# State products of a gated linear attention, head by head in four quarters of the array

## The diff under test

The state is kept head by head: rows 0 to 39 hold one head of a column block, rows 64 to 103 another, so that the state has 4 x 41 columns. A unit's state products become 16 matmuls of 64 x 64 weights by 41 columns where there were 8 of 64 x 80 by 82, and its carried products 16 of 40 x 64 by 41 where there were 8 of 80 x 64 by 82; weights are 64 wide where only 40 are a head's, and `kw` gets a zeroed pad at its end. To have each head's product come out on its rows, the loads bring a second copy of half of the values (`vx_s`), and queries and decays padded to 128 rows. `Cm` and its GpSimd work are gone; the state has six slots instead. VectorE updates it with one multiplication and one addition in place of four fused operations, and a unit's two PSUM banks are read as one tensor, so that most pairs of VectorE operations on them become one.

```diff
@@ -36,9 +36,10 @@
 REM = DM - 2 * P
 SUB, SUBS = 64, 2
 SIDE = HEADS // 2
-PACK, GROUPS = 2, 4
+STATES = 6
 VD = HD + 1
-KVO = DM + HEADS * VD + DM
+KV = DM + HEADS * VD + SIDE * VD
+KVO = KV + DM
 LAG = 3
 RING = 4
 DEEP = 6
...
@@ -111,13 +112,11 @@
 
         qk_s = sb("qk_s", [P, BUFS, 2, SIDE, CHUNK])
         D = sb("D", [P, BUFS, SIDE, CHUNK])
-        eG_b = sb("eG_b", [P, BUFS, GROUPS, CHUNK])
+        eG_b = sb("eG_b", [P, BUFS, SIDE, CHUNK])
         kvo_s = sb("kvo_s", [P, BUFS, KVO])
-        qe = sb("qe", [P, BUFS, GROUPS, CHUNK])
-        kw = sb("kw", [P, 2, DM])
-        C = sb("C", [P, SUBS, GROUPS * PACK * VD])
-        Cm = sb("Cm", [P, 2, SUBS, GROUPS * PACK * VD])
-        own = sb("own", [P, PACK, VD])
+        qe = sb("qe", [P, BUFS, SIDE, CHUNK])
+        kw = sb("kw", [P, 2, DM + SUB - HD])
+        C = sb("C", [P, STATES, SIDE * VD])
         nrm = sb("nrm", [P, 2, HEADS])
         x1 = sb("x1", [P, 2, DM + REM])
         cols = sb("cols", [P, 2, CHUNKS * SUBS, BATCH * SIDE])
...
@@ -128,7 +127,8 @@
         q_s, k_s = qk_s[:, :, 0], qk_s[:, :, 1]
         kn_s = kvo_s[:, :, 0:DM].rearrange("p n (h d) -> p n h d", h=HEADS)
         v_s = kvo_s[:, :, DM:DM + HEADS * VD].rearrange("p n (u h d) -> p n u h d", u=SUBS, h=SIDE)
-        o_s = kvo_s[:, :, DM + HEADS * VD:KVO]
+        vx_s = kvo_s[:, :, DM + HEADS * VD:KV].rearrange("p n (u j d) -> p n u j d", u=SUBS, j=2)
+        o_s = kvo_s[:, :, KV:KVO]
         GH = BATCH * HEADS
 
         more_hi, more_lo = xT[:, 0, 0:DEEP - RING, :], xT[:, 0, DEEP - RING:2 * (DEEP - RING), :]
...
@@ -141,17 +141,17 @@
         later = x1[:, 0, 0:CHUNK]
         keep_subs = keep.rearrange("p c (u t) -> p (c u) t", u=SUBS)
         sel = x2[:, :, :].rearrange("p t d -> p (t d)")[:, 0:SIDE * CHUNK].rearrange("p (h t) -> p h t", h=SIDE)
-        pairs = x1[:, 1, 0:GROUPS * PACK * HD].rearrange("p (g n) -> p g n", g=GROUPS)
         ident_r = g_hi[:, 0, 0:P]
         i_all = stage_f[:, 2, :]
         keep_all = r_f[:, 0, :]
         m_s = [g_f[0:GH, 0, :], g_f[0:GH, 1, :]]
         G_s = [t_f[0:GH, 0, :], t_f[0:GH, 1, :]]
 
-        acc = [bank(f"acc{t}") for t in range(TILES)]
-        h_bank = [bank("h0"), bank("h1")]
-        s_bank = [bank("s0"), bank("s1")]
-        x_bank = bank("x")
+        acc_banks, h_banks, s_banks, x_banks = banks("acc", TILES), banks("h", 2), banks("s", 2), banks("x", 1)
+        acc = [acc_banks[:, t, :] for t in range(TILES)]
+        h_bank = [h_banks[:, k, :] for k in range(2)]
+        s_bank = [s_banks[:, k, :] for k in range(2)]
+        x_bank = x_banks[:, 0, :]
         ring_bank = h_bank + s_bank
 
         gates_in = sem("gates_in")
...
@@ -253,11 +252,18 @@
 
             return unit(b, c) - TILES + 1
 
-        ROWS = PACK * HD
-        OUT = GROUPS * PACK * VD
-
-        def group_cols(g):
-            return slice(PACK * VD * g, PACK * VD * (g + 1))
+        OUT = SUBS * SIDE * VD
+
+        def head_cols(h):
+            return slice(VD * h, VD * (h + 1))
+
+        def rows_of(e):
+
+            return slice(SUB * e, SUB * e + HD)
+
+        def state_slot(c, u):
+
+            return (SUBS * c + u) % STATES
 
         def side(g):
             return slice(SUB * g, SUB * (g + 1))
...
@@ -416,10 +422,10 @@
                     g = g_dram[c, bass.ds(b, 1), SIDE * e:SIDE * (e + 1)].rearrange("a h t -> a (h t)")
                     sp.dma_start(D[side(e), p, :, :].rearrange("p h t -> p (h t)"),
                                  g.to_broadcast([SUB, SIDE * CHUNK])).then_inc(done, 16)
-                for i in range(PACK):
-                    x = e_dram[c, bass.ds(b, 1), i::PACK]
-                    n = len(range(i, HEADS, PACK))
-                    sp.dma_start(eG_b[HD * i:HD * (i + 1), p, 0:n, :], x.to_broadcast([HD, n, CHUNK])).then_inc(done, 16)
+                for e in range(2):
+                    x = e_dram[c, bass.ds(b, 1), SIDE * e:SIDE * (e + 1)].rearrange("a h t -> a (h t)")
+                    sp.dma_start(eG_b[side(e), p, :, :].rearrange("p h t -> p (h t)"),
+                                 x.to_broadcast([SUB, SIDE * CHUNK])).then_inc(done, 16)
 
             def load_scores(u):
 
...
@@ -584,6 +590,9 @@
         def unit_banks(b, c):
             return (s_bank, h_bank, acc[0:2])[c] if first(b, c) else s_bank
 
+        def unit_pair(b, c):
+            return (s_banks, h_banks, acc_banks[:, 0:2, :])[c] if first(b, c) else s_banks
+
         def scale_bank(c):
             return (h_bank[0], acc[0], x_bank)[c]
 
...
@@ -627,31 +636,33 @@
                     pe.wait_ge(x1_done, unit(b, c))
                 pe.wait_ge(kvo_in[c % BUFS], unit_loaded(b, c))
                 if isinstance(b, int) and unit(b, c) == 0:
+                    pe.wait_ge(pad_done, 1)
                     pe.wait_ge(kw0_done, 1)
                 else:
                     pe.wait_ge(kw_done, unit(b, c))
                 for u in range(SUBS if c < CHUNKS - 1 else 1):
-                    for g in range(2):
+                    for j in range(2):
                         for e in range(2):
-                            k = (SIDE * u + PACK * g) * HD
-                            last = nc.tensor.matmul(unit_banks(b, c)[e][0:ROWS, group_cols(2 * u + g)],
-                                                    kw[side(e), c % 2, k:k + ROWS],
-                                                    v_s[side(e), c % BUFS, u, PACK * g:PACK * (g + 1), :].rearrange("p h d -> p (h d)"),
-                                                    start=True, stop=True)
+                            k = (SIDE * u + 2 * e + j) * HD
+                            for r in range(2):
+                                v = v_s[side(r), c % BUFS, u, 2 * r + j, :] if e == r else vx_s[side(r), c % BUFS, u, j, :]
+                                last = nc.tensor.matmul(unit_banks(b, c)[r][side(e), head_cols(2 * u + j)],
+                                                        kw[side(r), c % 2, k:k + SUB], v, start=True, stop=True)
                 last.then_inc(U_done, 1)
 
             def unit_carried(b, c):
 
                 pe.wait_ge(qe_done, unit(b, c) + 1)
-                pe.wait_ge(C_done, middle(b, c))
-                for g in range(GROUPS):
+                pe.wait_ge(F_done, middle(b, c))
+                for h in range(SIDE):
                     for u in range(SUBS):
                         if c == 0 and u == 0:
                             continue
-                        state = Cm[0:ROWS, (c - 1) % 2, 1, :] if u == 0 else Cm[0:ROWS, c % 2, 0, :]
-                        last = nc.tensor.matmul(unit_banks(b, c)[g // 2][side(u), OUT:OUT + 2 * PACK * VD][:, group_cols(g % 2)],
-                                                qe[0:ROWS, c % BUFS, g, side(u)], state[:, group_cols(g)], start=False, stop=True,
-                                                skip_group_check=True)
+                        state = C[:, state_slot(c, u - 1), head_cols(h)]
+                        for e in range(2):
+                            last = nc.tensor.matmul(unit_banks(b, c)[e][side(u), OUT:OUT + SIDE * VD][:, head_cols(h)],
+                                                    qe[rows_of(e), c % BUFS, h, side(u)], state[rows_of(e), :], start=False, stop=True,
+                                                    skip_group_check=True)
                 last.then_inc(O_done, 1)
 
             def unit_within(b, c):
...
@@ -719,7 +730,11 @@
                 for c in range(TILES * SUBS):
                     at, t = columns_at(k, half) + c * n, (half * TILES * SUBS + c) * SUB
                     for e in range(2):
-                        mine = ident[0:GH, 0:GH].rearrange("p (b e h) -> p e b h", b=BATCH, e=2)[:, e]
+                        eye = ident[0:GH, 0:GH]
+                        if k == 0:
+                            mine = eye.rearrange("p (b e h) -> p e b h", b=BATCH, e=2)[:, e]
+                        else:
+                            mine = eye.rearrange("p (b i r j) -> p r b i j", b=BATCH, i=2, r=2)[:, e]
                         last = nc.tensor.matmul(x_bank[side(e), at:at + n], x[:, t:t + SUB], mine, start=True, stop=True)
                 last.then_inc(cols_T, 1)
 
...
@@ -815,8 +830,8 @@
 
             def spread_scales(c):
 
-                for g in range(GROUPS):
-                    last = nc.tensor.matmul(scale_bank(c)[0:ROWS, g * CHUNK:(g + 1) * CHUNK], pairs[:, g, :],
+                for h in range(SIDE):
+                    last = nc.tensor.matmul(scale_bank(c)[:, h * CHUNK:(h + 1) * CHUNK], sel[:, h, :],
                                             keep_all[:, c * CHUNK:(c + 1) * CHUNK], start=True, stop=True)
                 last.then_inc(eG_spread, 1)
 
...
@@ -887,13 +901,13 @@
             def first_scales(c):
 
                 act.wait_ge(eG_spread, c + 1)
-                copy(eG_b[0:ROWS, c, :, :].rearrange("p g t -> p (g t)"), scale_bank(c)[0:ROWS, :]).then_inc(eG_done, 1)
```

(139 more changed lines are left out.)

## The computation

```python
def _attn_ref(q, k, v, i_gate, f_gate, o_gate):   # q, k, v: (4, 8, 768, 40), float32
    ...
    for t in range(S):
        m_new = np.maximum(f_gate[:, :, t] + m, i_gate[:, :, t])
        f_stab = np.exp(f_gate[:, :, t] + m - m_new)
        i_stab = np.exp(i_gate[:, :, t] - m_new)
        m = m_new
        C = f_stab[:, :, None, None] * C + i_stab[:, :, None, None] * np.einsum('bhd,bhe->bhde', vt, kt)
        n = f_stab[:, :, None] * n + i_stab[:, :, None] * kt
        h_tilde = np.einsum('bhde,bhe->bhd', C, qt)
        nq = np.einsum('bhd,bhd->bh', n, qt)[:, :, None]
        y[:, :, t] = sigmoid(o_gate[:, :, t]) * h_tilde / np.maximum(np.abs(nq), 1.0)

# x: 3072 tokens x 320; two MLPs, w_in 320 x 2048, w_out 2048 x 320
h = x @ w_in;  x = np.maximum(0.01 * h, h) @ w_out
h = x @ w2_in; out = (h * np.cos(h)) @ w2_out
```

## Baseline

| | before |
|---|---|
| median of 3 runs | 818.16 us |
| profiled execution, its own time | 818.53 us |
| its span | 816.8 us |
| PE busy | 805.9 us (99%), 6953 instructions |
| PE weight loads busy | 782.8 us (96%) |
| VectorE busy | 631.1 us (77%), 1371 instructions |
| ScalarE busy | 466.6 us (57%) |
| GpSimd busy | 347.2 us (43%), 350 instructions |
| chain that ended last, PE's share | 88% |
| granted TensorE clock | 9 tenths or more in every slice |
| DMA traffic in the first slice (20 us) | 288 GB/s |
| DMA traffic over the whole span | 86 GB/s |

### One profiled run, no edit

The page is one execution under the profiler, slowest core; times in us unless marked ns, Lnnn a source line. Parts: engine busy times, 40 slices in busy tenths (PEclk is TensorE's granted clock), DMA queues, the critical chain, the costliest instruction groups (busy, mean ns, idle before and its releaser), DMA issues.

```text
span 816.8 us, 18114 instructions
## 1 busy us (share of the span) xinstructions
PE 805.9 (99%) x6953; PEld 782.8 (96%) x6953; DVE 631.1 (77%) x1371; ACT 466.6 (57%) x1037; POOL 347.2 (43%) x350
## 2 busy tenths in 40 slices
PE   8999999999999999999999999999999999999998
PEld 6888999999999999999999999999999999999998
DVE  8889777776777777777644688888888888888896
ACT  5554433443434334434356777777777777777776
POOL 5877553333343534433126543343434343433332
PEclk9999999999999999999999999999999999999999
DMA  9776243323223333240034401210010202020000
GB/s 288 220 201 195 91 123 105 129 80 129 81 93 131 122 104 128 81 144 31 2 116 127 164 2 49 73 50 25 9 65 1 74 1 73 1 73 1 2 24 25
DMA packets 36952, 70.10 MB, mean 86 GB/s; under 512 B 3524, under 2 KB 24068, under 8 KB 36868
## 3 DMA queue, kind: packets, MB, share of 16 engines
q1 hardware_dynamic: 36820, 68.91, 25.9%
q10 hardware_dynamic: 48, 0.05, 0.0%
HBM read 56.95 MB, written 11.99 MB: 84 GB/s over the span
## 4 chain that ended last, share of the span: by engine, by line
PE 88%; DVE 5%; POOL 2%; ACT 1%; issue 1%; DMA 1%; SPq 0%; DVEq 0%; POOLq 0%; ACTq 0%
PE h L698 32%; PE acc L711 13%; PE acc L713 13%; PE acc L712 12%; PE s L698 10%; PE x L674 2%; PE s L637 2%; PE s L652 2%; DVE r_f L1300 2%; PE s L617 2%; PE s L667 1%; DVE r_f L1298 1%; DMA raw_in<-w1i 1%; DVE g_f L1308 0%; POOL w_in L1526 0%
## 5 line engine op out<-in xcount | busy, mean ns | idle before, releaser
L698 PE MATMUL h<-xT,w_in 128*128 128x384 f32 x1536 | 305.9, 341 | 1.4 <-DVE w_in L1364 0.9
L698 PEld LDWEIGHTS h<-xT,w_in 128*128 128x128 f32 x1536 | 266.3, 188 | 5.5 <-DVE w_in L1364 1.1
L871 ACT ACTIVATE t_f<-h 128x384 f32<-128x384 f32 x192 | 94.1, 490 | 280.7 <-PE h L698 280.6
L711 PE MATMUL acc<-w_out,g_hi 128*128 128x320 f32 x756 | 237.1, 314 | 0.7 <-POOL g_lo L1600 0.3
L713 PE MATMUL acc<-w_out,g_lo 128*128 128x320 f32 x756 | 233.6, 309 | 0.0
L712 PE MATMUL acc<-w_out,g_hi 128*128 128x320 f32 x756 | 232.3, 307 | 0.0
L1600 POOL TENSOR_TENSOR g_lo<-g_f,g_hi 128x384 fp32r<-128x384 f32 x123 | 125.9, 1024 | 204.0 <-ACT g_hi L871 204.0
L1288 DVE TENSOR_TENSOR g_f<-h,t_f 128x384 f32<-128x384 f32 x128 | 71.2, 556 | 107.9 <-ACT t_f L871 107.4
L711 PEld LDWEIGHTS acc<-w_out,g_hi 128*128 128x128 f32 x756 | 142.0, 188 | 2.0 <-issue 1.1
L712 PEld LDWEIGHTS acc<-w_out,g_hi 128*128 128x128 f32 x756 | 142.1, 188 | 0.0
L713 PEld LDWEIGHTS acc<-w_out,g_lo 128*128 128x128 f32 x756 | 141.8, 188 | 0.0
(11 more groups left out here) (160 smaller groups left out, 834.3 us busy)
## 6 DMA issues: line engine op xcount, KB each, us to landing
qk_s<-qk SPq DMA_DIRECT2D x24, 512.0 KB, 4.7
kvo_s<-kvo SPq DMA_DIRECT2D x24, 484.0 KB, 4.9
x_dram<-stage SPq DMA_DIRECT2D x8, 960.0 KB, 4.2
xT<-x_dram SPq DMA_DIRECT2D x8, 960.0 KB, 4.8
D<-g_dram SPq DMA_DIRECT2D x42, 128.0 KB
qe<-q SPq DMA_DIRECT2D x24, 160.0 KB, 3.2
out<-x SPq DMA_DIRECT2D x24, 160.0 KB, 1.8
eG_b<-e_dram SPq DMA_DIRECT2D x42, 80.0 KB
```

Source lines behind the costliest of these rows:

```text
L698: last = nc.tensor.matmul(bank[:, 0:BLOCK], w(a), x[:, k, :], start=(n == 0), stop=(n == 7))
L711: nc.tensor.matmul(acc[t][:, 0:DM], hi[:, r], w_out[:, 0, j, :], start=(j == 0), stop=False)
L871: copy = lambda o, i, **k: nc.scalar.activation(o, i, ACT.Copy, **k)
```

## A guess before measuring

The prediction took TensorE to bound the kernel nearly everywhere: 818.2 us less 8.1 us from shorter state and carried products, plus 0.3 us lost in the prologue, gives 810.4 us, range 807.5 to 814.0 us.

## On the chip

New time over old: 0.9936, so faster.

The changed kernel takes 814.04 us (median of 4, 813.5 to 815.29) where the kernel before, run beside it, takes 819.09 us: a ratio of 0.9936, interval 0.9916 to 0.9956. A second set gave 813.16 against 819.87 us, 0.9933 (0.9917 to 0.9949).

What follows compares the result with a forecast made beforehand.

Steps and rivals of the forecast that it cites:

- 8.1 us gained by TensorE's products: 22 full state and 22 full carried products, gaining 0.19 and 0.18 us each: 22 x 0.37 us.
- 0.3 us lost in the prologue: Ahead of the first MLP: some 0.7 us from VectorE and GpSimd against some 1 us from larger loads.
- TensorE's products decide, and VectorE's and GpSimd's savings lie beside the path: TensorE, busy 99%, sets the time nearly everywhere; VectorE's and GpSimd's savings between the first MLP's matmuls don't count.
- an existing product of that shape: The product within a sub-chunk, 64 x 64 weights by 41 columns in four quarters, taking 0.56 us before the change.
- 0.37 us were forecast: Gain for each unit: 0.18 us from the carried product and 0.19 us from the state product.
- the step that a shorter product makes the prologue shorter: The 8.1 us sum counted the products' gain everywhere, prologue included, with 0.3 us net lost there otherwise.
- The feared delay of the weights by larger loads: About 180 KB more for each of three units ahead of the first weights, about 1.9 us; some 1 us reaches the MLP.
- The danger named, that quarters would not overlap: State and carried products would take 1.45 us each, 32 us more, near 850 us; chance of slower by over 0.3%: 0.03.

Runs made afterwards that it cites:

- the repeat: The changed kernel run and traced once more, nothing altered, to see its spread: 813.16 us.
- the first trace: The first profiled execution of the changed kernel, nothing altered; its own time 815.29 us.
- the quick order: The changed kernel's own order of carried matmuls, neighbours in different quarters of the array; the changed kernel takes 814.04 us.

## Review

### Why the prediction was right, and which term was off

The prediction was 810.4 us, 7.8 us less than before, from 8.1 us gained by TensorE's products and 0.3 us lost in the prologue. Measured were 814.04 against 819.09 us, 5.1 us less, and 6.7 us less in a second set of runs. The 814.04 us stand at the very top of the stated range (807.5 to 814.0 us); by its ratio, 0.9936, on the 818.16 us from which the prediction started, the kernel would take 812.9 us.

**TensorE's products decide, and VectorE's and GpSimd's savings lie beside the path: right.** TensorE was busy 99% of the span before and 98% after. With every part of VectorE's saving undone the kernel took 814.1 us, the same. GpSimd's saving was not tested by itself.

**The main cause of the gain: four quarters at once.** The state product fell from 0.73 to 0.61 us and the carried one from 0.72 to 0.58 us, though each has twice the instructions. With the same matmuls ordered so that neighbours share a quarter (and with it a PSUM bank, which no run parts from it), they took 1.36 and 1.35 us and the kernel 839.4 us. The prediction had put both at 0.54 us from an existing product of that shape, and so was 0.04 to 0.07 us short each; but that existing product itself, which nothing in the forecast touched, fell from 0.56 to 0.44 us. It is now followed by one of its own tile shape and not by one over 80 rows. (The Trainium skill, "TensorEngine Tiling (Array Packing)", Key Properties, says that a change of tiling mode drains the array; that would fit these 0.12 us, which no run took apart.) Together a unit gained 0.38 us where 0.37 us were forecast: that the two agree so closely is luck, a shortfall of 0.11 us covered by 0.12 us that nobody foresaw. From the product at 97.66 us to the one at 403.48 us the kernel before took 305.82 us; the repeat took from 98.31 to 397.66 us, 299.35 us, over 17 units: 6.47 us, or 0.38 us each, where the forecast's 8.1 us for 24 units come to 5.7 us. The rows, first of the kernel before, then of the repeat:

```profile
97.66 0.63 PE L667 MATMUL s<-kvo_s,D 64*64 64x41 f32 x32
...
403.48 0.68 PE L667 MATMUL s<-kvo_s,D 64*64 64x41 f32 x32
```

```profile
98.31 0.63 PE L678 MATMUL s<-kvo_s,D 64*64 64x41 f32 x32
...
397.66 0.68 PE L678 MATMUL s<-kvo_s,D 64*64 64x41 f32 x32
```

**The prologue: the mis-sized term.** The sum credited the first three units with their full gain and charged 0.3 us for the larger loads, about 0.7 us won in all. The first MLP in fact began 1.1 us later in the repeat (32.97 for 31.88 us) and 3.2 us later in the first trace (35.09 us). What failed is the step that a shorter product makes the prologue shorter. TensorE there issues three units' products almost without pause, and at twice the instructions it ran out of them: it stopped for 0.35 and 1.35 us in the repeat, 0.56 and 1.63 us in the first trace. It waited for the next 256 instructions to be loaded: in the repeat the transfers ended at 21.72 and 26.12 us and TensorE went on at 23.22 and 27.44 us, and every such stop on record ended 1.20 to 1.50 us behind a transfer. The stops keep their place in the count, 256 instructions apart, whatever product stands there: putting the first unit's products earlier moved the first stop from a carried into a state product, 64 instructions more at the start moved the second into the product ahead, and 8 more moved both by 8. They go when the same instructions come slower: with the three carried products of the prologue made 2 us longer by their order there was no stop and the kernel took 813.7 us, as quick as with the short ones. So in this stretch the products' gain is worth nothing; instructions, and not matmuls, set its pace. In four of eight traces with the quick order the granted clock fell to half for 3.4 us at the second stop, which costs another 1.6 us (from the stop's end to the MLP 7.17 us in the first trace, 5.53 us in the repeat). The stop's length alone doesn't decide it: the clock fell at stops of 1.32 to 1.74 us and held at stops of 1.05 to 1.71 us.

**What the prologue's rivals were worth.** VectorE's wide multiplication, not foreseen as a cost, took 1.45 us beside GpSimd's work for 0.33 us alone, and the third unit's state product waited for VectorE. Of the 1.1 us by which the MLP began later in the repeat, 0.66 us stood ahead of that product already; but with all of VectorE's part undone, which started it 0.63 us earlier, the first stop for instructions grew from 0.35 to 1.78 us and took it all back. The feared delay of the weights by larger loads is not settled: loading 192 KB more a unit made the kernel before 2.8 us slower, by its median, but a version of the changed kernel with fewer bytes carried costs of its own and was no faster. In the first MLP block the waits of the repeat were 0.9 us longer than before (1.82 for 1.47, 0.71 for 0.66 and 1.39 for 0.93 us), of which no run shows the cause.

**The sum, by the two traces.** The first MLP's start +1.09 us, from there to the unit at 97.66 us -0.44 us (the products' gain less 0.9 us of waits), the 17 units -6.47 us, the rest -0.38 us: -6.2 us, the difference of the spans 816.8 and 810.6 us. Both traces are of executions with a quick start. The kernel before has two clusters of times, 818.1 to 818.7 and 819.7 to 820.4 us, and its 819.09 us is the middle of two executions in each; the changed kernel's traces show both kinds of start and, in half of them, the clock's fall. So the medians moved by 5.1 and 6.7 us. **The danger named, that quarters would not overlap, did not come;** its price of 32 us was near what the order of one quarter cost, 26 us.

### What to carry to other kernels

Small products in four quarters pay only if neighbours in the stream use different quarters, and a product of the same tile shape next to them got cheaper too here (0.56 to 0.44 us). Count instructions, not only time, when such products are split further: where many follow each other without longer matmuls between, the stream of instructions can set the pace (here 256 of them were used up in 2.9 us and the next page let TensorE go on only after 4.2 us), a stop has its place in the count and not in the code, and speeding up another engine there only lengthened the stop. A stop of TensorE over 1 us was followed by a fall of the clock in half of the traces, so look at the granted clock behind it before the lost time is put down to anything else.

### What the runs showed of the hardware that was not expected

- **TensorE's instructions come in pages.** Instruction-queue packets of the busiest such queue went from 55 to 61; PE's matmuls and weight loads from 13,906 to 15,314, which is 54.3 and 59.8 times 256. In the repeat's prologue 4.22 us passed from one stop's end to the next (23.22 to 27.44 us), 2.86 us of them busy; over the traces with two stops it was 3.9 to 4.8 us. With 64 instructions more the same 256 took 3.4 us, so it is no fixed pace. Each stop ended 1.20 to 1.50 us behind the end of a 16,384-byte packet of that queue. The Trainium skill ("Runtime: NRT & Kernel Launch", Instruction fetch mechanics) gives the same 256 instructions and calls the cost mostly hidden; here it showed as stops of up to 1.78 us in the prologue, and the measurement decides.
- **Two kinds of start.** The first eight spread matmuls take 1.13 us in some executions and 2.05 us in others, behind the same 1.1 us pause. The traces' records of the granted clock begin, at full speed, at 5.4 to 6.1 us in the first kind and at 10.6 to 11.3 us in the second: the clock rose later there. The clock column of a window can't show it, since it reads 1.00 ahead of the first record. By the scores of the first unit a trace with the slow start is 1.8 us late (10.71 for 8.90 us). The kernel before has two clusters of times some 1.8 us apart (818.1 to 818.7 and 819.7 to 820.4 us, a few above), which would fit this; it has no trace from the upper one, so the link is not shown.
- **Matmuls of 8 columns over the whole array are no cheap filler.** 39 of them (78 rows, each with its weight load) took 16.5 us near the start, 0.21 us a row, as much as the warm-up matmuls of 128 columns just ahead of them (10 rows in some 2.2 us). The clock was still at its lower level there (the first record at full speed is at 24.6 us), so the 0.02 us of a matmul in quarters, at full speed, is no fair measure beside it:

```profile
4.22 16.65 PE L841 MATMUL acc<-ident 128*128 128x8 f32 x78
```
